# Sinks in their own bank, inverses in PSUM, two-pass ends of the down phases, and a re-ordered joint start

## The edit

- First chunk: the transposed sinks go to bank 4, the inverses to unused columns of score bank 0. The sinks are put into `probs_sink` twice (columns 0 and 64), so one 80-row copy replaces two 16-row copies after the transpose. Waits follow the new sharing.
- Later chunks: the inverse is also written into PSUM, beside the unit's scores, and the two scalings are `tensor_tensor` with a broadcast operand in place of `tensor_scalar`. A score waits until the unit two before is normalised. All slots of this attention move three products later.
- Down phases: the last three steps run for banks 0 and 1 first, then for banks 2 and 3.
- Joint start: the first weight block's high and low parts go into `g_raw` slots that are no longer needed; sums, splits and T1 are done earlier, the sums of block 2 later, and T4 is made by VectorE, no longer by GpSimd.

```diff
 def slot_base(n):
-    return 46 * n // 8 + (HOLE_WIDTH if n >= HOLE else 0)
+    return 46 * n // 8 + 3 + (HOLE_WIDTH if n >= HOLE else 0)
...
+LAST = 3
+def last_split(i):
+    return GATED - LAST - 1 <= where(i)[1] <= GATED - LAST
+def down_at(r, k):
+    f = r - DOWN
+    if f < F1 - LAST:
+        return f, k
+    half, n = divmod((f - F1 + LAST) * KT + k, 2 * LAST)
+    return F1 - LAST + n // 2, 2 * half + n % 2
 def y_beside(i, k):
     c, r = where(i - 1 if k == 0 else i)
-    return (c, (k - 1) % KT) if r == GATED - 1 and c < 2 and i < ALONE else None
+    m = {(GATED - 2, 1): 0, (GATED - 2, 2): 1, (GATED - 1, 3): 2, (GATED - 1, 0): 3}.get((r, k))
+    return (c, m) if m is not None and i < ALONE else None
...
-        EARLY_T_BANKS, EARLY_O_BANKS, EARLY_SINK_BANK = [T_BANK, 1], [O_BANK, 2], 5
-        EARLY_INVERSE_BANK = 4
+        EARLY_T_BANKS, EARLY_O_BANKS, EARLY_SINK_BANK = [T_BANK, 1], [O_BANK, 2], 4
+        INVERSE_BANK = S_BANKS[1]
+        INVERSE_COLUMNS = 2 * P + P
...
             def sinks_high(g, bank):
-                for row in (0, 64):
-                    act.activation(pt_sink[row:row + GROUP * NS, g % 2, :], ...)
+                act.activation(pt_sink[:, g % 2, :], source, ACT.Copy)
...
-                dve.tensor_scalar(probs_sink[:, g, h * NS:h * NS + NS], probs[:, u % 4, 2 * P:KC], inverse[:, u % 4:u % 4 + 1], None,
-                                  ALU.mult)
-                dve.tensor_scalar(probs_n[:, u % 4, :], probs[:, u % 4, 0:2 * P], inverse[:, u % 4:u % 4 + 1], None,
-                                  ALU.mult).then_inc(normalised, 1)
+                by = inverse_at(u)
+                dve.tensor_tensor(sink_blocks[:, g, 0:5:4, h * NS:h * NS + NS], probs[:, u % 4, 2 * P:KC].unsqueeze(1).broadcast_to([P, 2, NS]),
+                                  by.unsqueeze(1).broadcast_to([P, 2, NS]), ALU.mult)
+                dve.tensor_tensor(probs_n[:, u % 4, :], probs[:, u % 4, 0:2 * P], by.broadcast_to([P, 2 * P]), ALU.mult).then_inc(normalised, 1)
...
             def score(u):
-                wait_from(pe, masked, u - 1)
-                if bank == EARLY_SINK_BANK:
-                    wait_from(pe, pt_ready, u - 2 * T_LAG_EARLY if u < CHUNK_UNITS else CHUNK_UNITS)
+                if u < CHUNK_UNITS + 2:
+                    wait_from(pe, masked, u - 1)
+                else:
+                    pe.wait_ge(normalised, u - 1)
+                if bank == INVERSE_BANK and 3 < u < CHUNK_UNITS + 2:
+                    pe.wait_ge(normalised, u - 3 if u < CHUNK_UNITS else CHUNK_UNITS)
...
             def transpose_pair(p):
                 if p % 2 == 1:
-                    pe.wait_ge(masked, min(2 * (p + T_LAG_EARLY) + 1, CHUNK_UNITS))
...
             def invert_pair(p):
+                if 2 * p + 3 < CHUNK_UNITS:
+                    dve.wait_ge(scored, 2 * p + 4)
...
                 elif r < GATED:
-                    down1(c, r - DOWN, k)
+                    down1(c, *down_at(r, k))
...
-            def fourth_term():          # GpSimd: T4 = y_raw[2 + k] - T2, and its low part
...
+        first_wide_hi, first_wide_lo = (nc.alloc_sbuf_tensor_at(name, [P, WIDE], F32R, offset=g_raw_at + 4 * CH * at)
+                                        for name, at in (("first_wide_hi", 4), ("first_wide_lo", 8)))
...
-                    if i in (ALONE - 4, ALONE - 2):
-                        wide_high((i - ALONE + 4) // 2)
+                    if i in (ALONE - 7, ALONE - 4):
+                        wide_high((i - ALONE + 7) // 3)
...
-                if k == 3 and i in (ALONE - 6, ALONE - 4):
-                    wide_sums((i - ALONE + 6) // 2)
+                if k == 3 and i in (ALONE - 8, ALONE - 7):
+                    wide_sums(i - ALONE + 8)
...
-            for term in (T1, T2):
+            for make, split in ((T2, T2), (T3, T3), (None, B22), (T4, T4)):
                 for k in range(2):
-                    t_make(term, k)
-            # then the low parts of T2 and T1, T3 made, the low parts of T3 and B22
+                    if make is not None:
+                        t_make(make, k)
+                for k in range(2):
+                    if split is not None:
+                        t_low(split, k)
...
-                if p == 6 and s < JOINT - 2:
+                if p == (6 if s else 3) and s < JOINT - 2:
                     wide_sums(s + 2)
```

More of the change, by code:

```diff
@@ L118 @@
 WEIGHT_PLACE = {1: 1, 2: 2, 6: 3, 7: 4, 5: 5, 3: 6, 4: 7}
-T2, T1, T3, B22, T4 = range(5)
-T1_MADE, T2_MADE, T3_MADE = range(3)
+T1, T2, T3, B22, T4 = range(5)
+T1_MADE, T2_MADE, T3_MADE, T4_MADE = range(4)
 TERM = {6: T2, 7: T3, 5: T1, 3: B22, 4: T4}
@@ L192, in build, with wide_high_at, wide_low_at @@
         w_hi_wide, w_lo_wide = (a[:, :].rearrange("p (r n) -> p r n", r=3) for a in (w_hi_all, w_lo_all))
+        g_raw_at = nc.sbuf_base + -nc.sbuf_base % 32
         g_raw = sb("g_raw", [P, F1, CH])
+        first_wide_hi, first_wide_lo = (nc.alloc_sbuf_tensor_at(name, [P, WIDE], F32R, offset=g_raw_at + 4 * CH * at)
+                                        for name, at in (("first_wide_hi", 4), ("first_wide_lo", 8)))
+        def wide_high_at(s):
+            return w_hi_wide[:, WIDE_SLOTS[(s - 1) % 3], :] if s else first_wide_hi[:, :]
+        def wide_low_at(s):
+            return w_lo_wide[:, WIDE_SLOTS[(s - 1) % 3], :] if s else first_wide_lo[:, :]
         out_sb = g_raw[:, F2:F1, :]
@@ L251, in g_joint @@
             return spare[(n - F1) // KT][:, (n - F1) % KT, 2 * CH:3 * CH]
+        sink_blocks = probs_sink[:, :, :].rearrange("q g (c n) -> q g c n", n=GROUP * NS)
         ps = ctx.enter_context(nc.psum_tensor("ps", [P, 8, 512], F32))
@@ L452, in load_out @@
                 if b < RING:
-                    sp.wait_ge(wide_ready, 7 * (JOINT - 1 if b < 3 and b != 1 or b == 4 else JOINT))
+                    sp.wait_ge(wide_ready, 7 * (JOINT - 1 if b < 3 else JOINT))
                 else:
@@ L569, in wide_low @@
             def wide_low(s):
-                slot, wide = RAW_SLOTS[s % 3], WIDE_SLOTS[s % 3]
+                slot = RAW_SLOTS[s % 3]
+                if s == 0:
+                    pool.wait_ge(g_ready, FIRST_G[2] + F2)
                 for p in sorted(WEIGHT_PLACE, key=WEIGHT_PLACE.get):
@@ L577, in wide_low @@
                     raw = w_raw[:, slot, at + 2 * P:at + 4 * P] if at < 6 * P else w_raw[:, SUM_SLOTS[s % 2], at - 6 * P:at - 4 * P]
-                    pool.tensor_tensor(w_lo_wide[:, wide, at:at + 2 * P], raw, w_hi_wide[:, wide, at:at + 2 * P].bitcast(F32),
+                    pool.tensor_tensor(wide_low_at(s)[:, at:at + 2 * P], raw, wide_high_at(s)[:, at:at + 2 * P].bitcast(F32),
                                        ALU.subtract).then_inc(wide_ready, 1)
-            def fourth_term():
[L582 to L588, removed]
             qk_low_parts(1)
@@ L611, in _ @@
                 wide_low(s)
-                if s == 1:
-                    fourth_term()
             for b in range(OUT_STEPS):
@@ L642, in wide_high @@
             def wide_high(s):
-                slot, wide = RAW_SLOTS[s % 3], WIDE_SLOTS[s % 3]
+                slot = RAW_SLOTS[s % 3]
                 wait_load(act, STEPS + s)
-                if s < 3:
-                    wait_step_over(act, STEPS - 3 + s)
+                if s == 0:
+                    act.wait_ge(g_ready, FIRST_G[2] + F1 // 2)
+                elif s < 4:
+                    wait_step_over(act, STEPS - 4 + s)
                 else:
                     act.wait_ge(joint_done, PLACE[s - 3, 4])
-                act.activation(w_hi_wide[:, wide, 0:6 * P], w_raw[:, slot, 2 * P:8 * P], ACT.Copy).then_inc(wide_hi_ready, 1)
+                act.activation(wide_high_at(s)[:, 0:6 * P], w_raw[:, slot, 2 * P:8 * P], ACT.Copy).then_inc(wide_hi_ready, 1)
                 act.wait_ge(wide_summed, 4 * s + 4)
-                act.activation(w_hi_wide[:, wide, 6 * P:WIDE], w_raw[:, SUM_SLOTS[s % 2], :], ACT.Copy).then_inc(wide_hi_ready, 1)
+                act.activation(wide_high_at(s)[:, 6 * P:WIDE], w_raw[:, SUM_SLOTS[s % 2], :], ACT.Copy).then_inc(wide_hi_ready, 1)
             def out_weights_high(b):
@@ L684, in sinks_high @@
             def sinks_high(g, bank):
-                for row in (0, 64):
-                    act.activation(pt_sink[row:row + GROUP * NS, g % 2, :], ps[0:GROUP * NS, bank, 2 * P:3 * P] if bank == T_BANK
-                                   else ps[0:GROUP * NS, bank, EARLY_SINK_COLUMNS], ACT.Copy)
+                source = ps[0:SINK_ROWS, bank, 2 * P:3 * P] if bank == T_BANK else ps[0:SINK_ROWS, bank, 0:P]
+                act.activation(pt_sink[:, g % 2, :], source, ACT.Copy)
             def transposed_high(u):
@@ L741, in t_high @@
                 else:
[L742 to L745, removed]
+                    act.wait_ge(t_made, 2 * (T1_MADE, T2_MADE, T3_MADE, T4_MADE)[(T1, T2, T3, T4).index(term)] + k + 1)
                     source = t_raw[:, term, k, :]
@@ L821, in _ @@
```

(63 more changed lines are left out.)

23 lines of the change are left out of this document (6 added, 17 removed).

## The program it belongs to

```python
scores = scale * q @ k.T                       # B=2, H=8, S=768, D=64
keep = (pos_k < 4) | (0 <= pos_q - pos_k < 128)
a = exp(where(keep, scores, -1e9) - rowmax)
a = a / (a.sum(-1) + 1e-9)
x = (a @ v)                                    # to 1536 tokens x 512
h = x @ w_in                                   # 512 -> 2048
x = (h * sigmoid(1.702 * h)) @ w_out           # 2048 -> 512
out = (sigmoid(x @ w_gate) * (x @ w_val)) @ w_out2   # 512 -> 1536 -> 512
```

## Where the time went without the edit

| what | value |
|---|---|
| time, median of 3 (lowest to highest) | 692.63 us (692.28 to 692.98) |
| the profiled execution's own time | 694.76 us |
| its span | 693.0 us |
| PE (TensorE) busy | 667.6 us, 96% |
| PEld (weight load) busy | 550.7 us, 79% |
| DVE (VectorE) busy | 406.5 us, 59% |
| ACT (ScalarE) busy | 375.0 us, 54% |
| POOL (GpSimd) busy | 399.6 us, 58% |
| mean granted TensorE clock | 0.992 |

### Profiler output for the unedited kernel

The page is one execution under the profiler, slowest core; times in us unless marked ns, Lnnn a source line. Parts: engine busy times, 40 slices in busy tenths (PEclk is TensorE's granted clock), DMA queues, the critical chain, the costliest instruction groups (busy, mean ns, idle before and its releaser), DMA issues.

```text
span 693.0 us, 10838 instructions
## 1 busy us (share of the span) xinstructions
PE 667.6 (96%) x3562; PEld 550.7 (79%) x3562; DVE 406.5 (59%) x975; ACT 375.0 (54%) x774; POOL 399.6 (58%) x487
## 2 busy tenths in 40 slices
PE   7788999999999999999999999999979999999998
PEld 5666878788888887888888888888768888888886
DVE  7678475686655557755668543233596666635321
ACT  4788456666555556656666545353363454553531
POOL 6576465575665557665557355565564665548550
PEclk9999999999999999999999999999998999999999
DMA  6623443333324233235241223220001111043201
GB/s 177 199 77 106 149 138 109 106 109 120 107 93 137 91 113 117 97 102 183 92 139 61 92 73 107 95 91 31 30 31 62 45 47 61 31 152 122 95 28 61
DMA packets 24664, 67.13 MB, mean 97 GB/s; under 512 B 3712, under 2 KB 3712, under 8 KB 24608
## 3 DMA queue, kind: packets, MB, share of 16 engines
q1 hardware_dynamic: 24288, 65.91, 28.7%
q10 hardware_dynamic: 320, 0.52, 0.3%
HBM read 63.28 MB, written 3.15 MB: 96 GB/s over the span
## 4 chain that ended last, share of the span: by engine, by line
PE 81%; DVE 5%; issue 2%; ACT 1%; DVEq 0%; ACTq 0%
PE ps L1228 20%; PE ps L1229 20%; PE ps L1230 20%; PE ps L1309 5%; PE ps L1310 5%; PE ps L1311 5%; PE ps L1213 1%; PE ps L1214 1%; PE ps L1215 1%; DVE t_lo L1000 1%; PE ps L1176 1%; PE ps L1175 1%; PE ps L1185 1%; PE ps L1186 1%; DVE g_lo L1032 1%
## 5 line engine op out<-in xcount | busy, mean ns | idle before, releaser
L566 POOL TENSOR_TENSOR w_lo<-w_raw,w_hi 128x256 fp32r<-128x256 f32 x312 | 243.5, 811 | 165.2 <-ACT w_hi L640 141.4
L1228 PE MATMUL ps<-x_hi,w_hi 128*128 128x512 f32 (+2 forms) x344 | 138.1, 401 | 0.0
L1230 PE MATMUL ps<-x_hi,w_lo 128*128 128x512 f32 (+2 forms) x344 | 133.4, 388 | 0.0
L1229 PE MATMUL ps<-x_lo,w_hi 128*128 128x512 f32 (+2 forms) x344 | 133.3, 388 | 0.0
L1032 DVE TENSOR_TENSOR g_lo<-g_raw,g_hi 128x512 fp32r<-128x512 f32 x76 | 66.7, 880 | 74.3 <-ACT g_hi L682 74.2
L578 POOL TENSOR_TENSOR w_lo<-w_raw,w_hi 128x256 fp32r<-128x256 f32 x84 | 68.0, 844 | 50.0 <-ACT w_hi L650 48.5
L640 ACT ACTIVATE w_hi<-w_raw 128x1024 fp32r<-128x1024 f32 x66 | 69.7, 1056 | 43.3 <-PE ps L1230 38.7
L1228 PE MATMUL ps<-g_hi,w_hi 128*128 128x512 f32 x192 | 77.9, 406 | 1.1 <-DVE g_raw L963 0.8
L963 DVE SCALAR_TENSOR_TENSOR g_raw<-g_raw,ps 128x512 f32<-128x512 f32 x60 | 41.2, 686 | 63.2 <-ACT g_raw L729 53.1
L1230 PEld LDWEIGHTS ps<-x_hi,w_lo 128*128 128x128 f32 x344 | 64.6, 188 | 13.4
L1229 PE MATMUL ps<-g_lo,w_hi 128*128 128x512 f32 x192 | 75.1, 391 | 0.0
(11 more groups left out here) (129 smaller groups left out, 1377.9 us busy)
## 6 DMA issues: line engine op xcount, KB each, us to landing
w_raw<-in_w SPq DMA_DIRECT2D x78, 512.0 KB, 3.3
q_raw<-in_q_t SPq DMA_DIRECT2D x48, 128.0 KB, 3.6
w_raw<-in_w_joint SPq DMA_DIRECT2D x12, 512.0 KB, 3.2
k_raw<-in_k_t SPq DMA_DIRECT2D x44, 128.0 KB, 3.4
v_raw<-in_v_t SPq DMA_DIRECT2D x12, 256.0 KB, 3.5
out_x<-spare_hi SPq DMA_DIRECT2D x8, 256.0 KB, 2.2
out_x<-g_raw SPq DMA_DIRECT2D x4, 256.0 KB, 4.8
k_raw<-in_k_t ACTq DMA_DIRECT2D x4, 128.0 KB, 3.7
```

What stands on the lines that cost most here:

```text
L566: pool.tensor_tensor(w_lo[:, slot, at:at + part], w_raw[:, slot, at:at + part], w_hi[:, slot, at:at + part].bitcast(F32), ALU.subtract).th ...
L1228: pe.matmul(ps[:, bank, to], hi, act_hi, start=first, stop=False, skip_group_check=True)
L1229: pe.matmul(ps[:, bank, to], hi, act_lo, start=False, stop=False, skip_group_check=True)
L1230: return pe.matmul(ps[:, bank, to], lo, act_hi, start=False, stop=last, skip_group_check=True)
```

## Timing with the edit

Faster: a run takes 1.8% less time than it did.

The kernel takes 680.31 us (679.46 to 680.70) where before it took 692.45 us in the same comparison (691.77 to 692.98): a ratio of 0.9821, 95% interval 0.9809 to 0.9834, or 12.1 us less.

The account below looks back on a forecast made before the run. The matrix engine was taken as the bound, busy 667.6 of 693.0 us. Terms: 692.6 - 5 (first chunk) - 5.5 (joint start) + 1 (new waits) = 683.1 us; final figure 683.0, range 677.5 to 688.5.

Parts of the forecast that it names:

- the two places named for the gain: First chunk's attention and start of the joint phase, where TensorE idles or runs at low clock: 5 and 5.5 us.
- the term for the dense stretch: Dense stretch: cheaper normalising brings almost nothing because TensorE is full; two-pass ends add 1 us of waits.
- The joint start, forecast 5.5 us: Start of the joint phase: 5.5 us won of 6.7, a 3.7 us wait plus about 3 us lost to half clock.
- the four wide sums stand ahead of that sum: Joint start: wide sums, up to 0.95 us each, precede VectorE's C22 sum, for which TensorE waits 3.7 us.
- T1 into the down phase takes away VectorE work: Joint start: moving T1 into the down phase and four sums behind C22 removes about 7 us of VectorE work.
- T4 adds about 3.5 us: Joint start: making T4 on VectorE adds about 3.5 us to that engine's work.
- The first chunk, forecast 5 us: First chunk's attention: a separate sink bank removes the scores' 12.1 us wait for the low split; 5 us won.
- The waits of the odd scores for the normalisation: First chunk: odd scores now wait for the normalisation; named as a cost, without a size.
- were ScalarE full, 5.9 us of 46: First chunk: with ScalarE full, the 46 us stage would shrink by 13%, or 5.9 us.
- TensorE is full there: Dense stretch: TensorE has no room, so cheaper scaling (636 against 420 ns) brings almost nothing.
- the feared 1 us: Two-pass ends of the down phases: the last g split is needed earlier; 1 us of new waits over three phases.
- The other side: Three down phases: late last g splits cost 6.7 us each, 20 against 10.5 gained, about 702 us; slower: chance 0.04.

## Afterwards

### Why the prediction was right, and where its reasons were not

The kernel was predicted to go from 692.6 to 683.1 us (683.0 by the final figure), and went from 692.45 to 680.31 us, 12.1 us less. The direction, the two places named for the gain and the range held; the term for the dense stretch had the wrong sign, and the reasons behind the other two were incomplete.

**What bounds it.** Said: TensorE does, so only its idle and half-clock time pays. Right. The main cause of the measured outcome is the joint start, 7.1 us of the difference between the two traces: a 3.7 us wait of TensorE for VectorE's C22 sum and the stretch at the 1.2 GHz level behind it (0.50 from 519 to 525 us) are gone. In the trace with only T4 moved in the kernel before the wait is nearly the same (3.5 us) and the stretch about half as long; against it the gain is 5.5 us. Then come the first chunk, about 4.7 us, and the dense stretch, 2.1 us.

**The joint start, forecast 5.5 us, measured 5.5 to 7.1.** The step "the four wide sums stand ahead of that sum" was right but not the whole: moving them alone in the kernel before gave 4.5 us there (time ratio 0.9947), and left a 1.9 us wait for GpSimd's split of the next weights. "T1 into the down phase takes away VectorE work" was over-rated: with T1 late again 0.9 us were lost in the trace, with the sums put back 1.2, and both times are within the noise of the changed kernel's. The sums were put at up to 0.95 us each; the four that stand there took 1.20, 1.51, 0.95 and 0.83 us, and 0.42 each in the changed kernel. That difference is what the prediction left out, and the step that failed is "T4 adds about 3.5 us" to VectorE. T4 took 2.6 us there, and with T4 gone from GpSimd VectorE's other operations sped up: four splits went from 4.81 to 2.66 us, four sums from 4.3 to 1.5. With T4 alone moved in the kernel before, the splits and sums were as fast (2.7 and 1.5 us), VectorE did 2.6 us more work and the C22 sum came no later; but 2.0 us of new waits for ScalarE's high parts kept TensorE's wait at 3.5 us, and the time was the same (ratio 0.9999). With T1 late and the sums back, but all else as changed, 4.8 of the 7.1 us remained (ratio 0.9856): the wait was 1.2 us, and no half clock followed.

So the cause is the wait and the half clock behind it; the order of the sums and the speed of VectorE's operations both shorten that wait, and their gains don't add. Of the 7.1 us, 2.8 come as soon as the wait is short enough for the clock to stay at 1.00. Any of the three (the sums moved in the kernel before; the faster operations with the old order of the sums; all together) gets that part.

**The first chunk, forecast 5 us, measured about 4.7.** The mechanism was right: the 12.1 us of waits for the low split vanish, and 8.9 us of them return when the sinks go back to bank 5. The waits of the odd scores for the normalisation, named without a price, came to 3.7 us. The limit, "were ScalarE full, 5.9 us of 46", was too low: it took the busy share of 40 to 60 us (17.45 of 20) for the whole stage, and in 20 to 40 us ScalarE was busy for less:

```profile
20.00:40.00 20.00, 14.79 (x132) 12.47 (x131) 14.35 (x57) 15.88 (x44) 13.31 (x15) 1.00 0.62 190
```

What held the stage instead was not in the prediction. Attention ran up to 7.1 us ahead, reached q and k loads that stand behind 2 MB of weights, and waited: ScalarE 6.4 us for k, TensorE 4.0 us, and then the clock was 0.50. With the weight loads spread the kernel took 674.5 us (ratio 0.9729), and the stage ended 11 us earlier than in the trace of before. Loaded that way the own bank is worth 6.0 us, with the loads of the change 2.1. That the forecast size was met is luck: a limit that was too low stood in for one that wasn't seen.

**The dense stretch, forecast almost nothing won and 1 us lost, measured 2.1 us won.** The step "TensorE is full there" was drawn from its mean. TensorE in the kernel before had four waits there: 0.6 us for a low split of probabilities, 0.8 and 0.6 us for a gate, 0.3 us for a g split, 2.3 us in all. After the change there is one of 0.4 us. The difference, 1.9 us, is nearly the whole gain. No g split is late in the two-pass ends, so the feared 1 us isn't there. The scaling itself was cheaper for a reason the prediction didn't have. It set two means side by side (0.636 and 0.420 us); but the 22 of the 64 old scalings that ran while GpSimd did nothing took 0.35 us each, and the other 42 up to 1.46. The new form takes 0.41 us every time. No run divides the 2.1 us among the cheaper scaling, the shifted slots and the two-pass ends; that stays open.

**The other side.** Three long stalls for a late g split, 20 us, were named as the way to a slower kernel; none occurred.

### What to carry to other kernels

Before an operation moves between VectorE and GpSimd, compare VectorE's durations in the rows where GpSimd is busy and where it is idle: the move changes the price of all the others. Don't compare two forms of an operation by their means alone; look at the shortest and the longest of each. When a wait early in a kernel is taken away, look which loads the faster engines meet next, and issue the small loads that gate them ahead of large ones that are needed later. A stage that is full by its mean can still hold waits under 1 us; list them before calling its gain nothing.

### What the runs showed of the hardware

- VectorE's `tensor_tensor` operations with both inputs in SBUF were up to 3.6 times as long beside GpSimd's tensor operations: a 128x256 sum took 0.42 us alone and 0.83 to 1.51 us beside them, the 128x512 splits some 0.65 us each alone and 1.2 us beside them. The gating of 128x512 with one input in PSUM wasn't slowed: its mean over 60 is 0.686 us in the kernel before and 0.687 us after, all through stretches in which GpSimd is busy 60% of the time. The Trainium skill, page "SBUF — State Buffer", section "Who interferes with whom", says that a `tensor_tensor` with both inputs in SBUF contends with GpSimd's reads, and that an instruction with at most one SBUF input, outside the two-port modes, does not; the traces agree.
- The 128x256 scaling of the probabilities took 0.636 us on average as a `tensor_scalar` with its data in SBUF (0.34 to 1.46 in single rows, 0.35 in all 22 that ran with GpSimd idle) and 0.414 us as a `tensor_tensor` whose factor lies in PSUM (0.41 to 0.42 in all 64, GpSimd busy or not).
- TensorE's granted clock fell to 0.50 behind waits of 3.5 and 3.7 us at the joint start and of 3.0 to 4.2 us in the first chunk (the changed kernel and four of its variants), and stayed at 1.00 behind those of 1.0 to 1.9 us at the joint start. How long it stays down varies: about 6.8 us behind the wait of 3.7 us, which cost 2.8 us, and about 3.4 us behind that of 3.5 us, which cost 1.7. The wait alone doesn't settle it: in the kernel before the clock was 0.50 from 17 to 19 us behind a wait of 2.3 us, and in the variant with only the sums moved, whose code is the same there, it stayed at 1.00.
